# Six attention steps spread over the first two units of products, with two operands prepared beside them

### What does this kernel compute?

```python
kv  = einsum('bhsd,bhse->bhde', k, v)          # q, k, v: (4, 8, 576, 64)
out = einsum('bhsd,bhde->bhse', q, kv)
out = out / sqrt(mean(out*out, -1) + 1e-6) * g_norm
x = out.transpose(0, 2, 1, 3).reshape(2304, 512)
x = ((x @ w_a) * (x @ w_b)) @ w_out            # w_a, w_b: (512, 1536), w_out: (1536, 512)
out = (sigmoid(x @ w_gate) * (x @ w_val)) @ w_out2
```

### What was edited?

The tables that place the preparation of the first tile and unit are moved: weight sums from steps 7 and 8 to 9 and 10, the splits of weight groups 0 to 2 to steps 9 to 16, and the fourth weight group behind product 0 of unit 0. The fourth token sum (T4) also moves there, and operands 0 to 5 of the first tile are split in the order 0, 3, 5, 1, 2, 4 (`X_FIRST`), with each token sum one step ahead of the split that reads it. The six late steps are no longer tied to unit 1: with products numbered 0 to 13 over units 0 and 1, q is transposed behind products 0, 2, ... 10 and the steps run behind 1, 3, ... 11. The copies of the last batch's kv go ahead of the squares of steps 16 and 17. The matmul that opens bank B moves from before product 0 to before its last matmul. The warm-up is two matmuls of 512 columns and a third behind the first keys-times-values product, in place of four of 128 columns.

```diff
--- before.py
+++ after.py
@@ -75,12 +75,19 @@
         {i + 1: (b + 1, i) for i in range(HEAD_PAIRS)} for b in range(1, BATCHES - 1)]
 
 
-    W_SUMS_AT = {7: (0, 1), 8: (2, 3)}
-    W_HI_AT, W_LO_AT = {7: (0,), 8: (1,), 9: (2,), 10: (3,)}, {7: (0,), 9: (1,), 10: (2,), 11: (3,)}
-    T_SUMS_AT = {11: (0,), 12: (1,), 14: (2,), 17: (3,)}
-    X_HI_AT = {8: (0,), 11: (1,), 12: (2,), 13: (3,), 14: (4,), 16: (5,)}
-    X_LO_AT = {9: (0,), 12: (1,), 13: (2,), 15: (3,), 16: (4,), 17: (5,)}
-    WARM_UP = 4
+    W_SUMS_AT = {9: (0, 1), 10: (2, 3)}
+    W_HI_AT, W_LO_AT = {9: (0,), 12: (1,), 15: (2,)}, {10: (0,), 13: (1,), 16: (2,)}
+
+    X_FIRST = (0, 3, 5, 1, 2, 4, 6)
+    T_SUMS_AT = {11: (0,), 12: (1,), 13: (2,)}
+    X_HI_AT = {8: (0,), 9: (3,), 10: (5,), 12: (1,), 13: (2,), 14: (4,)}
+    X_LO_AT = {9: (0,), 10: (3,), 11: (5,), 13: (1,), 14: (2,), 15: (4,)}
+
+
+    QUERY_AT = {0: 18, 2: 19, 4: 20, 6: 21, 8: 22, 10: 23}
+    ATTEND_AT = {1: 18, 3: 19, 5: 20, 7: 21, 9: 22, 11: 23}
+    X_AT = {0: 15, 1: 16, 3: 17, 6: 18, 8: 19, 10: 20, 12: 21, 14: 22, 16: 23}
+    WARM_UP = 2
     LAG = 3
     PAIR_COLS = 2 * R * DH
     assert 2 * DH == P and BATCHES % 2 == 0 and HEADS * DH == D and ROWS * R == SEQ and R % 2 == 0
@@ -145,10 +152,10 @@
             return 4 if s % 2 == 0 or s >= LATE else 3
 
         def att_place(s):
-            return (2, 5, 6)[s % 3]
+            return (2, 5, 6)[s % 3] if s < LATE else (5, 6)[s % 2]
 
         def xT_place(s):
-            return 4 if s in (ALL_STEPS - 3, ALL_STEPS - 1) else 7
+            return 7
 
         def before_in_bank(place, s):
             return max((i for i in range(s) if place(i) == place(s)), default=-1)
@@ -307,6 +314,9 @@
 
         T_OF = {1: 1, 2: 2, 4: 3, 6: 4}
         T_PLACE = {1: 0, 2: 1, 6: 2}
+
+        def x_count(tau, i):
+            return 7 * tau + (i if tau else X_FIRST.index(i)) + 1
 
         def fresh(u):
 
@@ -767,9 +777,6 @@
                 before = before_in_bank(att_place, s)
                 if before >= 0:
                     pe.wait_ge(normed_ready, before + 1)
-                if s == LATE:
-
-                    pe.wait_ge(c21_a_ready, 1)
                 for a in range(GROUP):
                     last = pe.matmul(bank[att_place(s)][0:ROWS, a * P:(a + 1) * P], qT[:, s % 2, a, :],
                                      kv[:, b % 2, group * GROUP + a, :], start=True, stop=True)
@@ -777,8 +784,6 @@
 
             def transpose_x(s):
                 pe.wait_ge(normed_ready, s + 1)
-                if xT_place(s) == qT_place(s):
-                    pe.wait_ge(qT_ready, ALL_STEPS)
                 before = before_in_bank(xT_place, s)
                 if before >= 0:
                     pe.wait_ge(x_ready, before + 1)
@@ -791,32 +796,24 @@
 
             def late(v, i):
 
-                if v == 0 and i in (1, 3, 5):
-                    transpose_x(LATE - LAG + i // 2)
-                if v == 0 and i == 6:
-                    transpose_q(LATE)
-                if v == 1:
-                    if i < STEPS:
-                        attend(LATE + i)
-                    if i + 1 < STEPS:
-                        transpose_q(LATE + i + 1)
-                    if i >= LAG:
-                        transpose_x(LATE + i - LAG)
-                if v == 2 and i < 2:
-                    transpose_x(LATE + 4 + i)
+                k = 7 * v + i
+                if k in QUERY_AT:
+                    transpose_q(QUERY_AT[k])
+                if k in ATTEND_AT:
+                    attend(ATTEND_AT[k])
+                if k in X_AT:
+                    transpose_x(X_AT[k])
 
             def product(tau, v, i):
                 u = unit(tau, v)
                 g = u // 2
                 if v == 0:
-                    pe.wait_ge(x_lo_ready, 7 * tau + i + 1)
+                    pe.wait_ge(x_lo_ready, x_count(tau, i))
                 if i == 0:
                     pe.wait_ge(w_lo_ready, 4 * u + 1)
                     if u == 0:
                         pe.wait_ge(kv_lower_ready, HEAD_GROUPS * (BATCHES - 1) + 1)
 
-                    if u == 2:
-                        pe.wait_ge(normed_ready, LATE + 4)
                     if u >= 2:
                         pe.wait_ge(h21_ready if u % 2 else c21_a_ready, g)
 
@@ -844,6 +841,8 @@
                 to, at = product_bank(u, ROLE[i]), W_PLACE[i]
                 for c in range(2):
                     for n_pass, (w, xx) in enumerate(((w_hi, x_hi), (w_hi, x_lo), (w_lo, x_hi))):
+                        if u == 0 and i == 0 and c == 1 and n_pass == 2:
+                            open_bank()
                         last = pe.matmul(to[:, 0:HT], w[:, u % 2, at, c, :], xx[:, i, c, :],
                                          start=(OPENS[i] and c == 0 and n_pass == 0),
                                          stop=(c == 1 and n_pass == 2), skip_group_check=True)
@@ -851,8 +850,6 @@
 
             def open_bank():
 
-                pe.wait_ge(x_lo_ready, 1)
-                pe.wait_ge(w_lo_ready, 1)
                 pe.wait_ge(normed_ready, LATE - 2)
                 pe.matmul(product_bank(0, BANK_B)[:, 0:HT], w_hi[:, 0, 4, 0, :], x_hi[:, 0, 0, :], start=True, stop=True)
 
@@ -939,10 +936,15 @@
                         last.then_inc(project_done, 1)
 
             pe.wait_ge(zeros_done, 3)
+            def warm_up():
+                pe.matmul(bank[7][:, :], kv[:, 0, 4, :], kv[:, 0, 4:HEADS, :].rearrange("p h e -> p (h e)"),
+                          start=True, stop=True)
+
             for _ in range(WARM_UP):
-                pe.matmul(bank[7][:, 0:P], kv[:, 0, 1, :], kv[:, 0, 0, :], start=True, stop=True)
+                warm_up()
             pe.wait_ge(identity_done, 1)
             keys_times_values(0, 0)
+            warm_up()
             keys_times_values(0, 1)
             transpose_q(0)
             transpose_q(1)
@@ -959,8 +961,6 @@
                     transpose_x(s - LAG)
                 if i == STEPS - 1 and s + 1 < LATE:
                     transpose_q(s + 2)
-            open_bank()
-
             for tau in range(ALL_TILES):
                 lag = 2 if tau else 3
                 for v in range(UNITS):
@@ -1011,6 +1011,8 @@
 
             def write_x(s):
                 act.wait_ge(xT_done, s + 1)
+                if s == 0:
+                    act.wait_ge(g_loaded, 32)
                 b, r, group = place_of(s)
                 first = b * SEQ + r * ROWS
                 act.activation(x[:, 2 * group:2 * group + 2, first:first + 2 * ROWS],
@@ -1018,23 +1020,20 @@
                                ACT.Copy, scale=g_col[:, 0:1]).then_inc(x_ready, 1)
 
             def late(v, i):
-                if v == 0 and i == 0:
+                k = 7 * v + i
+
+                if k == 0:
+                    split_w(0, 3)
+                if k in QUERY_AT:
+                    copy_q(QUERY_AT[k])
+                if k - 1 in ATTEND_AT:
+                    root(ATTEND_AT[k - 1])
+                if k == 2:
                     split_x(0, 6)
-                if v == 0 and i in (1, 3, 5):
-                    write_x(LATE - LAG + i // 2)
-                if v == 0 and i == 6:
-                    copy_q(LATE)
-                if v == 1:
-                    if i < STEPS:
-                        square(LATE + i)
-                    if i + 1 < STEPS:
-                        copy_q(LATE + i + 1)
-                    if i >= LAG:
-                        write_x(LATE + i - LAG)
-                    if i < STEPS:
-                        root(LATE + i)
-                if v == 2 and i < 2:
-                    write_x(LATE + 4 + i)
+                if k in ATTEND_AT:
+                    square(ATTEND_AT[k])
+                if k in X_AT:
+                    write_x(X_AT[k])
 
             def split_w(u, g):
                 if u >= ALL_UNITS:
@@ -1141,9 +1140,10 @@
             copy_kv(0, 0)
             copy_q(0)
             copy_q(1)
-            act.wait_ge(g_loaded, 32)
             for s in range(LATE):
                 b, i = divmod(s, STEPS)
+                if b == BATCHES - 2 and i in (STEPS - 2, STEPS - 1):
+                    copy_kv(b + 1, i - STEPS + 2)
                 square(s)
                 if i + 2 < STEPS:
                     copy_q(s + 2)
@@ -1154,9 +1154,9 @@
                 root(s)
                 if s == 1:
                     copy_kv(0, 1)
-                if i == STEPS - 2:
+                if i == STEPS - 2 and b < BATCHES - 2:
                     copy_kv(b + 1, 0)
-                if i == STEPS - 1:
+                if i == STEPS - 1 and b < BATCHES - 2:
                     copy_kv(b + 1, 1)
                 if i == STEPS - 1 and s + 1 < LATE:
                     copy_q(s + 2)
@@ -1299,14 +1299,19 @@
                 if v == 0 and i == 0:
                     invert(LATE - 1)
                     normalise(LATE - 1)
+                k = 7 * v + i
+                if k == 0:
+                    sum_tokens(0, 3)
+                if k == 1:
```

(17 more changed lines are left out.)

### What did one profiled run look like?

The page is one execution under the profiler, slowest core; times in us unless marked ns, Lnnn a source line. Parts: engine busy times, 40 slices in busy tenths (PEclk is TensorE's granted clock), DMA queues, the critical chain, the costliest instruction groups (busy, mean ns, idle before and its releaser), DMA issues.

```text
span 894.3 us, 15805 instructions
## 1 busy us (share of the span) xinstructions
PE 878.6 (98%) x5565; PEld 859.6 (96%) x5565; DVE 650.5 (73%) x1264; ACT 516.8 (58%) x1051; POOL 17.3 (2%) x81
## 2 busy tenths in 40 slices
PE   7998999999999999999999999999999999999998
PEld 6987999999999999999999999988999999999998
DVE  1587988974777895577995888974777894676673
ACT  3587755553655574555584655663666574656453
POOL 1121100000000000000000000000000000000000
PEclk9899999999999999999999999999999999999999
DMA  9992297788267584336484667889367586436276
GB/s 254 256 233 93 89 320 263 282 279 286 103 207 252 196 287 137 141 132 217 150 275 135 215 242 263 277 300 334 136 199 254 193 285 185 141 127 218 89 240 203
DMA packets 102286, 189.78 MB, mean 212 GB/s; under 512 B 6848, under 2 KB 57792, under 8 KB 102208
## 3 DMA queue, kind: packets, MB, share of 16 engines
q1 hardware_dynamic: 102096, 188.67, 64.5%
q10 hardware_dynamic: 112, 0.10, 0.0%
HBM read 146.28 MB, written 42.47 MB: 211 GB/s over the span
## 4 chain that ended last, share of the span: by engine, by line
PE 91%; DVE 3%; ACT 2%; issue 2%; DMA 1%; POOL 0%; SPq 0%; POOLq 0%; DVEq 0%; ACTq 0%
PE bank L847 56%; PE bank L935 10%; PE bank L933 10%; PE bank L885 6%; PE bank L888 5%; PE bank L758 2%; DMA kv_in<-in_v_dram 1%; PE bank L774 1%; DVE sum_sq L1274 0%; DVE x_lo L1362 0%; PE bank L745 0%; ACT w_hi L1050 0%; PE bank L788 0%; DVE t_raw L1387 0%; ACT squares L1004 0%
## 5 line engine op out<-in xcount | busy, mean ns | idle before, releaser
L847 PE MATMUL bank<-x_hi,w_hi 128*128 128x384 f32 x1008 | 339.1, 336 | 2.2 <-ACT kv L998 1.7
L847 PE MATMUL bank<-x_hi,w_lo 128*128 128x384 f32 x1008 | 337.9, 335 | 0.0
L847 PE MATMUL bank<-x_lo,w_hi 128*128 128x384 f32 x1008 | 337.4, 335 | 0.0
L847 PEld LDWEIGHTS bank<-x_hi,w_hi 128*128 128x128 f32 x1008 | 189.1, 188 | 6.3 <-issue 3.2
L847 PEld LDWEIGHTS bank<-x_lo,w_hi 128*128 128x128 f32 x1008 | 189.3, 188 | 2.3
L847 PEld LDWEIGHTS bank<-x_hi,w_lo 128*128 128x128 f32 x1008 | 189.2, 188 | 0.0
L1096 ACT ACTIVATE h_parts<-h 128x384 fp32r<-128x384 f32 x184 | 95.8, 523 | 81.4 <-PE bank L935 25.1
L1357 DVE TENSOR_TENSOR w_lo<-s_raw,w_hi 128x512 fp32r<-128x512 f32 x144 | 99.0, 687 | 47.3 <-ACT w_hi L1050 46.7
L1357 DVE TENSOR_TENSOR w_lo<-w_raw,w_hi 128x512 fp32r<-128x512 f32 (+1 forms) x144 | 79.8, 554 | 72.8 <-ACT w_hi L1050 72.8
L1398 DVE TENSOR_TENSOR h_parts<-h,h_parts 128x384 fp32r<-128x384 f32 x184 | 100.2, 554 | 22.2 <-ACT h_parts L1096 21.9
L1185 ACT ACTIVATE bank<-bank 128x384 f32<-128x384 f32 x72 | 34.2, 475 | 104.0 <-PE bank L847 104.0
(11 more groups left out here) (93 smaller groups left out, 863.3 us busy)
## 6 DMA issues: line engine op xcount, KB each, us to landing
wo<-wo_dram SPq DMA_DIRECT2D x60, 512.0 KB, 5.1
s_raw<-s_dram SPq DMA_DIRECT2D x48, 512.0 KB, 4.7
wo<-wo_sums_dram SPq DMA_DIRECT2D x48, 512.0 KB, 4.5
s_dram<-s_raw SPq DMA_DIRECT2D x24, 512.0 KB, 4.8
wo_dram<-wo SPq DMA_DIRECT2D x24, 512.0 KB, 5.1
wo_sums_dram<-h_parts SPq DMA_DIRECT2D x12, 1024.0 KB, 7.1
w_raw<-in_moe_w_a_dram SPq DMA_DIRECT2D x18, 512.0 KB, 3.8
w_raw<-in_moe_w_b_dram SPq DMA_DIRECT2D x18, 512.0 KB, 3.7
```

Source lines behind the costliest of these rows:

```text
L847: last = pe.matmul(to[:, 0:HT], w[:, u % 2, at, c, :], xx[:, i, c, :], start=(OPENS[i] and c == 0 and n_pass == 0), stop=(c == 1 and n_pas ...
```

### How fast was the old version?

| | before |
|---|---|
| median of the runs | 894.29 us |
| the profiled execution's own time | 896.1 us |
| its span | 894.3 us |
| TensorE busy | 878.6 us (98%) |
| VectorE busy | 650.5 us (73%) |
| ScalarE busy | 516.8 us (58%) |
| share of TensorE in the chain that ended last | 91% |
| longest wait in that chain up to 115 us | 12.37 us from 7.85 us, for the load of `kv_in` |
| first matmul of a product | 69.76 us |
| granted clock of TensorE over the execution | 0.996 |

### What was expected?

From about 50 us VectorE, then TensorE, was taken to hold the kernel, so an earlier product stream counts: 2.7 + 0.7 + 0.8 - 0.3 = 3.9 us off 894.3 gives 890.4 us, 8 in 10 between 887.8 and 892.8.

### Faster or slower?

Run time stayed within half a per cent, down by 0.35%.

The changed kernel takes 891.60 us, median of 7 runs (890.95 to 892.16), against 894.29 for the kernel before (7 runs, 893.82 to 896.09): a ratio of 0.9965, 95% interval 0.9954 to 0.9977. That is 2.7 us by the medians.

The account below looks back on a forecast made before the run.

Parts of the forecast that it names:

- 2.7 us from two waits of TensorE at the first products: Between 68 and 74 us, earlier kv copies and a later opening matmul remove nearly all of 1.7 and 1.0 us waiting.
- 0.7 us from taking a token sum and a weight remainder out of the part ahead of unit 0: Before the first product VectorE loses 0.94 and 0.42 us of work; of up to 1.4 us, about 0.7 counted.
- 0.8 us from evening out VectorE: In the late part, spreading the six steps evens out VectorE's load, where TensorE idles 0.87 us; gain about 0.8 us.
- 0.3 us back for handshakes: In unit 0, the work moved there costs back perhaps 0.3 us in handshakes.
- The rival: In unit 0, copies or sums queue, TensorE waits some 0.9 us per attend call, about 896 us; slower by over 0.2%: 0.05.
- Nothing from the warm-up: Warm-up lies more than 10 us before the half-speed stretch from 20 to 30 us, so it was counted as nothing.

### Why the time fell, and which terms of the prediction held

**The main cause is the spreading of the six late attention steps over the first two units.** With this alone in the kernel before (and the earlier transposes of steps 15 to 17 and the later split of operand 6 that go with it), the rest of the change left out, the kernel took 891.38 us against 894.25, ratio 0.9963 (0.9948 to 0.9978). The whole change took 891.60 against 894.29, ratio 0.9965. Nothing else of the change that was tried alone brought as much: the earlier kv copies and later opening matmul alone gave 893.96 against 894.49 (ratio 0.9994, 0.9984 to 1.0004), and the new start alone 892.81 against 894.43 (0.9983, 0.9970 to 0.9996). On top of the spread the new start brought nothing measurable: 890.85 against 891.38 on the same chip.

**How the spread works.** In the kernel before, all six steps ran in unit 1, which took 16.25 us with VectorE busy for 13.95 of them, and the steps finished late: their normalised results came up to 100.9 us, in unit 2, where TensorE's weight loads waited 1.5 us for two of them. Unit 2 took 9.08 us. Spread out, unit 2 took 8.05 us and waited for none, and units 0 and 1 together took 25.40 us with the whole change and 25.26 with the spread alone, instead of 26.36. The three units together, from ScalarE's first seed copy to its fourth, took 35.44 us before, 33.31 with the spread alone and 33.45 with the whole change, while VectorE's busy time in them stayed at 29.8 us (29.6 with the spread alone). So VectorE had no less to do. Of the 2.0 us that the three units lost with the whole change, the weight loads' idle time accounts for 1.4.

The profiles place 2.1 us of the 2.9 in these units for the spread alone. For the whole change 2.0 us are in the units, and the new tables hold back the first seed copy (40.07 us after step 5's square, 38.77 with the old tables), so that only 1.3 us are left at the fourth copy against the kernel before (73.52 against 74.82); where the rest of its 2.7 us lies is only in part known.

The Trainium skill, Perfetto Trace Analysis, "Optimization Strategy", says that where the most-contended engine changes over time, interleaving those regimes may help. This trace agrees in that the three units became 2.0 us shorter when the attention steps, which VectorE paces, were laid over two units of products instead of one. Its section "Identifying the Most-Contended Engine" warns that matmul busy time is no good measure of TensorE's headroom and points, beside the share of peak arithmetic, to the share of the weight loads. This trace agrees as well: in unit 1 the matmuls looked busy for 15.95 of 16.25 us, and over the three units the idle time of the weight loads went from 3.1 to 1.7 us, that of the matmuls only from 1.5 to 0.7.

**The total was right, its make-up was not.** I forecast 890.4 us, 3.9 us less, between 887.8 and 892.8; it came to 891.6, 2.7 less. That the total came out is luck in good part: 3.4 of the 3.9 us came from two terms that brought nothing measurable, and the term that carries the result was put at 0.8. The terms:

- *2.7 us from two waits of TensorE at the first products (1.0 ahead of product 0 for the opening matmul, 1.7 behind it for the kv copies).* This step failed. The waits did go, but not the time. Taken away by themselves in the kernel before, product 1 started 2.3 us sooner, but this gained 0.65 us at the first seed copy and nothing at the second, which came 49.49 us after the square of step 5 both with and without them; the time was 893.96 against 894.49, ratio 0.9994. TensorE then waited inside unit 0 for copies into `x` (1.7 us) and for the seed copy (0.4 us). VectorE was busy for 8.64 of that unit's 10.76 us and kept its place: it took up the sum of step 17's squares 37.81 us after step 5's square, against 37.79 in the kernel before. A wait of TensorE was read as a cost without asking whether the engine that feeds it would move.
- *0.7 us from taking a token sum and a weight remainder out of the part ahead of unit 0.* This did not come. With the old tables put back the changed kernel took 890.59 against 894.49 for the kernel before (ratio 0.9960), and its first seed copy came 1.3 us sooner, not later. So the new tables pushed the first seed copy back by 1.3 us in spite of the work taken out ahead of it. Which entry of the tables does it was not tried. They have one use that the forecast did not count: in five of nine profiles with the old tables VectorE waited 0.2 to 0.9 us for a load of `w_raw` before the first weight sums, and in none of five with the new ones.
- *0.8 us from evening out VectorE.* The mechanism was right and the size too small. The trace shows 2.1 us over the three units with the spread alone, and the time 2.9 us. I had priced TensorE's idle time from 93 to 102 us, 0.87 us. Nearly all of it is two waits of 0.57 and 0.29 us for the last normalised steps in unit 2, which became 1.03 us shorter. What I left out is the gain in units 0 and 1 together, 1.1 us, and the gaps that only the weight loads show.
- *0.3 us back for handshakes.* In unit 0 TensorE's matmuls stood idle for 0.67 us after the change (0.7 for a normalised step) and 0.65 before, so nothing of this size shows there; no run isolates it. The rival, in which TensorE waits 0.9 us for a late copy or sum at each of the six steps, 896 us in all, did not come about in the spread order. It is real in another: with the steps one behind each product of unit 1 in the changed kernel, TensorE waited 8.1 us for normalised steps, and the time was 906.50 against 894.49.
- *Nothing from the warm-up.* Not contradicted: alone it gave 893.40 against 894.43, ratio 0.9989 (0.9978 to 1.0000). The same number came from the moved wait for `g_norm`, which I had not seen in the diff. That wait held ScalarE for 5.55 us, but little of it came through, which I put down to the loads (DMA share 1.06 to 1.11 up to 40 us): with both start edits undone the changed kernel kept its gain (891.73 against 894.43) although its first square was 4.1 us later.

**What the clock has to do with it.** Part of the gain may be clock. The kernel before ran with a granted clock of exactly 1.000 in 16 of 68 executions beside the experiments, at 893.6 us on average; the other 52, at 0.992 to 0.999, took 894.8. Kernels with the spread were at 1.000 in 38 of 48. So up to 0.9 us of the gain, the distance of 893.6 from the mean of all 68 (894.5), is consistent with fewer half-speed stretches. The rest isn't clock: among executions at exactly 1.000 alone, the kernels with the spread average 891.2 us (38 executions), 2.4 us under the 893.6 of the kernel before. That is near the 2.0 to 2.1 us by which the three units became shorter in the profiles. In three profiles of kernels with the late steps behind unit 1 such a stretch began near 68 us, right behind the two waits at the first products, and in that of the kernel before at 20 us. Kernels with the spread are not free of them: one profile has a stretch from 10.5 to 13.6 us, another from 51.5 to 54.6. With the copies and the opening matmul moved, the kernel before ran at 1.000 in 10 of 12 executions and still gained no measurable time, so the clock's share is not shown as a cause of its own.

**Why the two profiles overstate it.** The profiles differ by 4.5 us, the medians by 2.7. The profiled execution of before had a half-speed stretch from 20 to about 27 us and reached step 5 at 33.04 us, where four profiles with the old start and no such stretch at 20 us reached it at 28.54 to 29.98. On the other side the profiled execution after lost 0.8 us to a load of `wo` at 326 us that another profile of the same kernel doesn't show.

### What carries over to other kernels?

Before a wait on the critical engine is counted as a gain, look at how full the engine is that feeds the next stage: here 2.7 us of waits went away and the second seed copy came at the same hundredth of a microsecond. Side work behind a stream of products can pay when it is spread over more of them: here VectorE's share of the fullest unit went from 13.95 of 16.25 us to 10.50 of 11.36, so that its busy share did not fall, and what fell was TensorE's waiting, in that unit and in the one behind it. A difference between two single profiles isn't the gain of a change; compare stretches from a common milestone, and check whether the granted clock dipped in one of them or an engine waited for a load in it: the spread alone looked 0.6 us worse than it was through one such wait.

### What did the runs show of the hardware?

The clock's dip is not fixed by the program. Two kernels, each the kernel before with the new warm-up and one of them with the wait for `g_norm` moved as well, ran nearly alike around the first products. TensorE waited 1.02 us before the opening matmul in both, and then 1.68 us in the one and 1.67 in the other. In the first, the granted clock then fell (us, PE busy and instructions, granted clock, DMA share, GB/s):

```profile
68.00:70.00 2.00, 1.32 (x4) 0.56 0.00 0
```

In the second, with the same busy time in the same window, it did not:

```profile
68.00:70.00 2.00, 1.32 (x9) 1.00 0.00 0
```

At 20 us it is the same: the profile of the kernel before has a half-speed stretch there, and that of the changed kernel with its start put back does not, though its first square also waited until 17.14 us. In every window that lay wholly inside such a stretch the clock was 0.50, which is 1.2 of 2.4 GHz. The Trainium skill, TensorE: Matmul & The Clock Gate, "Part 1: The HAM clock gate", describes the half rate after idling, and these windows agree with the level of 0.50.

The kernel before scattered over 6.6 us (891.87 to 898.48, 68 executions) and the changed one over 2.0 (890.12 to 892.16, 13 executions). The slowest executions were below full clock, but the 16 at exactly 1.000 still spread over 2.8 us (891.87 to 894.63), so the dips do not explain all of the scatter.
